# The first expert unit's tokens: gathered from token rows in DRAM instead of read back from scattered slots

## The edit

While attention runs, its output is also stored as token rows in a DRAM tensor `x_rows`, in 16 stores. Routing compares each token's slot with the numbers 0 to 255 (`hits`), and TensorE turns the hits into the token numbers of the first 256 slots. Two indirect DMAs gather those rows from `x_rows` straight into `x_in`. The 12 scatters stand in the expert block now; the load of the second unit and the first write of `y_out` wait for them. The low parts of w1 are VectorE's and those of w2 GpSimd's; in expert 0 VectorE makes all eight. `y_out` and the second buffer of low parts lie where `x_all` was.

```diff
-EARLY_PIECES = 4
+EARLY_PIECES = 2
 # attention, SyncE
+        def store_rows(pair):
+            b, at = divmod(pair * 2 * D, DM)
+            for half in range(2):
+                sp.wait_ge(s_norm, 4 * pair + 2 * half + 2)
+                c = b * T + 3 * half
+                sp.dma_start(x_rows.rearrange("(c p) d -> p c d", p=P)[:, c:c + 3, at:at + 2 * D],
+                             x_all[:, 3 * half:3 * half + 3, pair * 2 * D:(pair + 1) * 2 * D]).then_inc(s_rows, 16)
...
+            if pair >= 2:
+                store_rows(pair - 2)
+        for pair in range(NPAIRS - 2, NPAIRS):
+            store_rows(pair)
 # routing, SyncE
-        for r in range(EARLY_PIECES):
-            sp.wait_ge((s_wlv, s_wlp)[r % 2], r // 2 + 1)
-            load_piece(sp, w1, w2, stage, s_st, 1, r)
-        sp.wait_ge(s_sc, 16 * NC)
 # routing, GpSimd
-        pool.wait_ge(s_clear, 2 * 16 * (NHEADS // 2))
-        pool.wait_ge(s_pos, 1)
-        for c in range(NC):
-            b, t = divmod(c, T)
+        pool.wait_ge(s_rows, 2 * 16 * NPAIRS)
+        for j in range(2):
+            pool.wait_ge(s_first, j + 1)
             nc.gpsimd.indirect_dma_start(
-                out=x_slots, out_offset=bass.IndirectOffsetOnAxis(ap=pos[:, c:c + 1], axis=0),
-                in_=x_all[:, t, b * DM:(b + 1) * DM], in_offset=None).then_inc(s_sc, 16)
+                out=x_in[:, j, :], out_offset=None, in_=x_rows,
+                in_offset=bass.IndirectOffsetOnAxis(ap=first[:, j:j + 1], axis=0)).then_inc(s_xin0, 16)
 # routing, VectorE, behind the slots
+        for c in range(NC):
+            nc.vector.tensor_scalar(hits[:, c, :], route.slots[:], slot[:, c:c + 1], None, ALU.is_equal).then_inc(s_hits, 1)
+        dve.wait_ge(s_tok, 1)
+        for j in range(2):
+            nc.vector.tensor_scalar(first[:, j:j + 1], first_ps[:, j, 0:1], first_ps[:, j, 1:2], None,
+                                    ALU.add).then_inc(s_first, 1)
 # routing, TensorE
+        for c in range(NC):
+            pe.wait_ge(s_hits, c + 1)
+            for j in range(2):
+                last = nc.tensor.matmul(first_ps[:, j, :], hits[:, c, j * P:(j + 1) * P], route.token[:, c, :],
+                                        start=c == 0, stop=c == NC - 1)
+        last.then_inc(s_tok, 1)
 # experts, SyncE, prologue
-            load_x(0)
-            for r in range(EARLY_PIECES, NP):
+            for r in range(NP):
+                free_piece(0, r)
                 load_piece(sp, w1, w2, stage, s_st, 1, r)
             sp.wait_ge(s_xt, 1)
+            sp.wait_ge(s_sc, 16 * NC)
             load_x(1)
 # experts, GpSimd
-            for r in range(1, NP, 2):
+            for r in range(NP // 2, NP):
                 piece_low(pool, nc.gpsimd, s_wlp, e + 1, 1 - w, r)
+        pool.wait_ge(s_clear, 2 * 16 * (NHEADS // 2))
+        for c in range(NC):
+            b, t = divmod(c, T)
+            nc.gpsimd.indirect_dma_start(
+                out=x_slots, out_offset=bass.IndirectOffsetOnAxis(ap=pos[:, c:c + 1], axis=0),
+                in_=x_all[:, t, b * DM:(b + 1) * DM], in_offset=None).then_inc(s_sc, 16)
+        pool.wait_ge(s_wlp, NP // 2)
+        pool.wait_ge(s_sc, 16 * NC)
 # experts, VectorE
-            x_low(0)
+            for r in range(EARLY_PIECES, NP):
+                if r == NP // 2:
+                    x_low(0)
+                dve.wait_ge(s_wh, r + 1)
+                nc.vector.tensor_tensor(w_lo[0][:, r, :], stage[:, r, :], w_hi[0][:, r, :].bitcast(F32),
+                                        ALU.subtract).then_inc((s_wlv, s_wlp)[r // (NP // 2)], 1)
...
-                    piece_low(dve, nc.vector, s_wlv, e + 1, 1 - w, 2 * n)
+                    piece_low(dve, nc.vector, s_wlv, e + 1, 1 - w, n)
             x_low(g + 1)
             dve.wait_ge(s_out, 16 * g + 16)
+            dve.wait_ge(s_sc, 16 * NC)
 # experts, TensorE
-                pe.wait_ge(s_wh, NP * e + NP)
-                pe.wait_ge(s_wlv, NP // 2 * (e + 1))
-                pe.wait_ge(s_wlp, NP // 2 * (e + 1))
+                pe.wait_ge(s_wh, NP * e + NP // 2)
+                pe.wait_ge(s_wlv, NP // 2 * e + NP // 2)
...  # behind the up matmuls
+            if first:
+                pe.wait_ge(s_wh, NP * e + NP)
+                pe.wait_ge(s_wlp, NP // 2 * (e + 1))
```

More of the change, by code:

```diff
@@ L27 @@
 N_CONSTS = 20
-ROUTE_CONSTANTS = 19
+ROUTE_CONSTANTS = 24
 STICKY = -1.5 * 2.0 ** -23
@@ L69, in __init__ @@
         self.ones_b = sb("ones_b", [P, P], BF16)
+        self.slot_i = sb("slot_i", [P, UNIT], I32)
+        self.slots = sb("slots", [P, UNIT], BF16)
+        self.token_i = sb("token_i", [P, 2, NC], I32)
+        self.token = sb("token", [P, NC, 2], BF16)
 def routing_constants(nc, pool, route, ident, s_w, s_route):
@@ L82, in routing_constants @@
     done(nc.gpsimd.memset(route.resets[:], 1.0))
-    pool.wait_ge(s_route, 4)
+    done(nc.gpsimd.iota(route.slot_i[:], pattern=[[1, UNIT]], base=0, channel_multiplier=0))
+    done(nc.gpsimd.iota(route.token_i[:, 0, :], pattern=[[P, NC]], base=0, channel_multiplier=0))
+    done(nc.gpsimd.iota(route.token_i[:, 1, :], pattern=[[0, NC]], base=0, channel_multiplier=1))
+    pool.wait_ge(s_route, 7)
+    done(nc.gpsimd.tensor_copy(route.slots[:], route.slot_i[:]))
+    done(nc.gpsimd.tensor_copy(route.token[:].rearrange("p c k -> p k c"), route.token_i[:]))
     done(nc.gpsimd.tensor_scalar(route.e_rev[:], route.iota[:], -1.0, float(E), ALU.mult, ALU.add))
@@ L101, in routing_constants, with attention @@
     pool.wait_ge(s_route, ROUTE_CONSTANTS)
-def attention(nc, ctx, qT, kT, v, proj, x_all, ident, zeros, load_routing, s_w, route, clear):
+def attention(nc, ctx, qT, kT, v, proj, x_all, ident, zeros, load_routing, s_w, route, clear, x_rows, s_rows):
     def sb(name, shape, dt=F32):
@@ L580, in expert_weights @@
     w_hi = [sb(f"w_hi{n}", [P, NP, PIECE], F32R) for n in range(2)]
-    w_lo = [sb(f"w_lo{n}", [P, NP, PIECE], F32R) for n in range(2)]
+    w_lo = [sb("w_lo0", [P, NP, PIECE], F32R)]
     s_st = [sem(f"e_st{r}") for r in range(NP)]
@@ L598, in load_piece, with routing @@
     sp.dma_start(dst, src).then_inc(s_st[r], 16)
-def routing(nc, ctx, route, w1, w2, x_all, pos, gate, chunk_tab, x_slots, s_clear, weights):
+def routing(nc, ctx, route, w1, w2, x_rows, s_rows, x_in, s_xin0, pos, gate, chunk_tab, weights):
     def sb(name, shape, dt=F32):
@@ L626, in routing @@
     slot = sb("slot", [P, NC])
+    hits = sb("hits", [P, NC, UNIT], BF16)
+    first = sb("first", [P, 2], U32)
     expo = sb("expo", [P, NC, E])
@@ L634, in routing @@
     rank_ps = banks[:, 5, 0:E * NC]
+    first_ps = banks[:, 0:2, 0:2]
     count_ps = banks[:, 4, NC:NC + E]
@@ L639, in routing @@
     s_fresh = sem("r_fresh")
-    s_rows = sem("r_rows")
+    s_lines = sem("r_lines")
     s_srow = sem("r_srow")
@@ L646, in routing @@
     s_cnt = sem("r_cnt")
-    s_pos = sem("r_pos")
+    s_hits = sem("r_hits")
+    s_tok = sem("r_tok")
+    s_first = sem("r_first")
     s_dif = sem("r_dif")
     s_exp = sem("r_exp")
-    s_sc = sem("r_sc")
     block = ctx.enter_context(nc.Block())
@@ L669, in _ @@
         nc.gpsimd.tensor_scalar(new[:], keep[:, 0, :], -1.0, 1.0, ALU.mult, ALU.add).then_inc(s_keep, 1)
-        pool.wait_ge(s_clear, 2 * 16 * (NHEADS // 2))
-        pool.wait_ge(s_pos, 1)
-        for c in range(NC):
-            b, t = divmod(c, T)
+        pool.wait_ge(s_rows, 2 * 16 * NPAIRS)
+        for j in range(2):
+            pool.wait_ge(s_first, j + 1)
             nc.gpsimd.indirect_dma_start(
-                out=x_slots, out_offset=bass.IndirectOffsetOnAxis(ap=pos[:, c:c + 1], axis=0),
-                in_=x_all[:, t, b * DM:(b + 1) * DM], in_offset=None).then_inc(s_sc, 16)
+                out=x_in[:, j, :], out_offset=None, in_=x_rows,
+                in_offset=bass.IndirectOffsetOnAxis(ap=first[:, j:j + 1], axis=0)).then_inc(s_xin0, 16)
     @block.scalar
     def _(act):
-        act.wait_ge(s_rows, 1)
+        act.wait_ge(s_lines, 1)
         nc.scalar.copy(keep_row[:], rows[0]).then_inc(s_srow, 1)
@@ L711, in _ @@
         dve.wait_ge(s_srow, 1)
-        dve.wait_ge(s_rows, 2)
+        dve.wait_ge(s_lines, 2)
         nc.vector.tensor_tensor_scan(expert_row[:], keep_row[:], rows[1], 0.0, ALU.mult, ALU.add).then_inc(s_scan, 1)
@@ L733, in _ @@
         link(nc.vector.tensor_reduce(slot[:], rank[:].rearrange("p e c -> p c e"), AX.X, ALU.add))
-        nc.vector.tensor_copy(pos[:], slot[:]).then_inc(s_pos, 1)
+        for c in range(NC):
[4 more added lines that the diff above has]
+                                    ALU.add).then_inc(s_first, 1)
+        nc.vector.tensor_copy(pos[:], slot[:])
         nc.vector.tensor_copy(chunk_tab[:, 0, :], route.units[:, 1:E + 1])
@@ L744, in _ @@
         nc.vector.tensor_tensor(gate[:], chosen[:], expsum[:], ALU.mult)
-        for r in range(NP):
+        for r in range(EARLY_PIECES):
             dve.wait_ge(s_wh, r + 1)
```

(40 more changed lines are left out.)

## What the kernel has to compute

```python
# x: attention output, (2, 768, 512); w1 (8, 512, 1024); w2 (8, 1024, 512)
logits = einsum('bsd,de->bse', x, w_gate)
local_gate = sigmoid(einsum('bsd,de->bse', x, w_local))
for b in range(2):
    prev_e = -1
    for s in range(768):
        fresh_e = argmax(logits[b, s])
        e = fresh_e if s == 0 or local_gate[b, s] < 0.5 else prev_e
        prev_e = e
        p = softmax(logits[b, s])
        h = maximum(x[b, s] @ w1[e], 0.0)
        out[b, s] = p[e] * (h @ w2[e])
# then: theta = x @ w_theta; y = w_tok_r @ (x cos theta) + w_tok_i @ (x sin theta)
#       u = x + y; result = u + relu(u @ w_ch)
```

## Where the time went without the edit

| what | value |
|---|---|
| time, median of 3 runs | 701.87 us (701.21 to 703.61) |
| the profiled execution's own time | 702.36 us |
| its span in the profile | 700.5 us |
| mean granted TensorE clock | 0.958 |
| PE busy | 622.7 us (89% of the span) |
| DVE busy | 415.6 us (59%) |
| ACT busy | 349.9 us (50%) |
| POOL busy | 251.8 us (36%) |

### Profiler output for the unedited kernel

One profiled execution on the slowest core, in us unless ns is written; L12 is line 12 of the kernel. 1 busy time (PEld: TensorE's weight loads), 2 busy tenths in 40 slices (PEclk: granted clock), 3 DMA queues, 4 the chain that ended last, 5 costly groups with the idle time before them and its releaser, 6 DMA issues. The chain is left out here.

```text
span 700.5 us, 10307 instructions
## 1 busy us (share of the span) xinstructions
PE 622.7 (89%) x3677; PEld 494.6 (71%) x3678; DVE 415.6 (59%) x717; ACT 349.9 (50%) x524; POOL 251.8 (36%) x191
## 2 busy tenths in 40 slices
PE   3899999999999994049999999999468999999998
PEld 1666676666667762049998999899356888878886
DVE  6667777776777655506644664461268867833412
ACT  3767767677776763215543554351255765521200
POOL 5652706345270000806534653460245532200000
PEclk9999999999999997559999999999879999999999
DMA  9204260715336004877557755710452102331201
GB/s 296 80 2 127 107 224 10 233 32 203 102 133 229 35 1 180 335 264 241 198 207 258 246 188 207 258 32 31 140 191 106 31 1 90 118 123 32 105 30 61
DMA packets 50975, 96.09 MB, mean 137 GB/s; under 512 B 16624, under 2 KB 16624, under 8 KB 50928
## 3 DMA queue, kind: packets, MB, share of 16 engines
q1 hardware_dynamic: 48720, 88.38, 36.8%
q0 software_dynamic: 1920, 6.29, 2.5%
q10 hardware_dynamic: 288, 0.79, 0.3%
HBM read 69.23 MB, written 26.21 MB: 136 GB/s over the span
## 5 line engine op out<-in xcount | busy, mean ns | idle before, releaser
L365 DVE TENSOR_REDUCE scores<-scores 128x1 f32<-128x768 f32 x96 | 92.8, 966 | 41.9 <-PE scores L480 40.7
L881 POOL TENSOR_TENSOR w_lo<-stage,w_hi 128x1024 fp32r<-128x1024 f32 x28 | 85.2, 3061 | 86.0 <-ACT w_hi L876 86.0
L306 ACT COPY probs_t<-turned 128x768 f32<-128x768 f32 x96 | 76.7, 799 | 63.0 <-PE turned L489 62.7
L314 ACT ACTIVATE probs<-scores,bias,scale 128x768 f32<-128x768 f32 x96 | 95.4, 993 | 13.1 <-DVE bias L372 12.6
L489 PE MATMUL turned<-ident,probs 128*128 128x128 f32 x576 | 80.3, 276 | 5.1 <-ACT probs_t L306 5.1
L489 PEld LDWEIGHTS turned<-ident,probs 128*128 128x128 f32 x576 | 68.0, 142 | 14.3 <-issue 11.5
L970 PE MATMUL up<-xt_hi,w_hi 128*128 128x256 f32 x256 | 73.6, 287 | 2.0 <-DVE xt_lo L923 2.0
L970 PE MATMUL up<-xt_lo,w_hi 128*128 128x256 f32 x256 | 73.4, 287 | 0.0
L970 PE MATMUL up<-xt_hi,w_lo 128*128 128x256 f32 x256 | 73.4, 287 | 0.0
L501 PE MATMUL pv<-probs_t,v_in 128*64 128x384 f32 x384 | 72.3, 498 | 0.9 <-ACT probs_t L306 0.9
L480 PE MATMUL scores<-k_aug,q_aug 76*128 76x384 f32 x192 | 60.0, 394 | 7.6 <-DVE k_aug L358 5.1
(11 more groups left out here) (159 smaller groups left out, 1217.1 us busy)
## 6 DMA issues: line engine op xcount, KB each, us to landing
stage<-in_w SPq DMA_DIRECT2D x64, 512.0 KB, 4.9
x_slots<-zeros SPq DMA_DIRECT2D x7, 1024.0 KB, 8.5
y_slots<-zeros SPq DMA_DIRECT2D x7, 1024.0 KB, 10.4
wt_raw<-in_w_tok SPq DMA_DIRECT2D x9, 768.0 KB, 4.5
q_raw<-in_qT SPq DMA_DIRECT2D x16, 384.0 KB, 5.2
k_raw<-in_kT SPq DMA_DIRECT2D x14, 384.0 KB, 6.0
x_in<-x_slots SPq DMA_DIRECT2D x10, 512.0 KB, 5.9
y_slots<-y_out SPq DMA_DIRECT2D x8, 512.0 KB, 2.8
```

Source lines behind the costliest of these rows:

```text
L306: nc.scalar.copy(probs_t[j % 2][:, a, :, t % 3 * P:(t % 3 + 1) * P].rearrange("k (b n) q -> k b n q", b=2), turned[:, :, 0:HALF].rearrange ...
L314: nc.scalar.activation(probs[g % 3][:].rearrange("p (b n) -> p b n", b=2), scores[g % 2][:, :, 0:HALF], ACT.Exp, bias=bias[:, pair, a, t:t ...
L365: nc.vector.tensor_reduce(neg_max[g % 2], scores[g % 2][:, :, 0:HALF], AX.XY, ALU.max, negate=True).then_inc(s_neg, 1)
L881: name.tensor_tensor(w_lo[w][:, r, :], stage[:, r, :], w_hi[w][:, r, :].bitcast(F32), ALU.subtract).then_inc(done, 1)
```

## Measured

New time over old: 0.9899, so faster.

| what | before | after |
|---|---|---|
| time, median of 5 runs | 702.46 us (701.21 to 703.61) | 695.83 us (690.30 to 697.09) |
| the profiled execution's own time | 702.36 us | 690.30 us |
| its span | 700.5 us | 688.5 us |
| mean granted TensorE clock | 0.958 | 0.968 |

The ratio is 0.9899 (95% interval 0.9879 to 0.9918): 6.6 us faster (1.0%), where 15 (2.1%) were forecast. The profiled execution was the shortest of its five; the others took 694.8 to 697.1 us.

What follows compares the result with a forecast made beforehand. The prediction took one serial path from routing to the first expert unit, with TensorE idle, as the bound. Its sum was 701.9 - 15.8 (earlier first unit) + 1 (second unit's wait) = 687 us, range 683.5 to 692.

Steps and rivals of the forecast that it cites:

- The first unit would start 15.8 us earlier, at 293.2 us: Between routing and first expert unit: scatters leave the path, transposes start at 289.2 and up matmuls at 293.2, 15.8 us earlier.
- The twelve comparisons of slots: New on the path after routing: twelve 128x256 hit comparisons, estimated 0.25 to 0.35 us apiece, 3.5 us together.
- the gathers: New on the path before the transposes: two gathers, 3.2 us of issue with their start, about 2.4 to land.
- Copying the attention output to DRAM: End of attention: its last stores may add 0.4 us before the transposes.
- The second unit's tokens would come 1 us late: At unit 1: x_in, loaded after the scatters, lands at 312 to 315; TensorE wants it at 312; 1 us charged.
- All later units would stay bound by TensorE: Later expert units: stay bound by TensorE, fully busy from 340 to 490 us before the change; no time added.
- The forecast's rival, late low parts that hold up every unit by 2.5 us (704 us): Expert units: late GpSimd lows delay stage pieces, x_in and stores; seven waits, 17.5 us back, 704; slower given 0.03.
- The mixer was taken as unchanged: Behind the experts: the forecast's sum has no term for the mixer.

## Review

### Why the prediction was wrong: the start was right, the wait for the second unit's tokens was mis-sized

The kernel became 6.6 us faster (702.46 to 695.83 us, ratio 0.9899), and 15 were forecast. The main cause of the gain is what was forecast: TensorE no longer waits for twelve scatters before the first expert unit. The main cause of what is missing is that the second unit's tokens still wait for them: from the first up matmul to the second unit (unit 1; the first is unit 0) 2.5 to 6.6 us were lost, where 1 was charged. In a second trace of the changed kernel (696.83 us; the median is 695.83) the span is 9.3 us longer than the forecast has it: the wait and the clock behind it account for 5.6, an idle time at the start of unit 2 for 2.0, the mixer for 2.5, and the first unit's start was 0.9 better than forecast.

**The first unit would start 15.8 us earlier, at 293.2 us. Right.** It starts at 291.64 and 292.28 us in two traces of the changed kernel, 308.94 before: 16.7 to 17.3 us. The twelve comparisons of slots took 2.44 us, not 3.5, and the gathers were issued by 284.8 us, not 286.4. Against that, 2.9 us and not 2.4 passed until the transposes, and the profile names the entry into the expert block as their releaser, which was no term of the sum. Copying the attention output to DRAM cost nothing that shows: the slots are known at 278.0 and 278.8 us, and were at 278.7 before.

**The second unit's tokens would come 1 us late. This step failed.** The mechanism was named, and the load's 3.5 to 7.2 us as well; the term was too small. The sum had the scatters end at 305 and land at 308, and TensorE wanting the tokens at 312. TensorE wants them at 311.1 to 311.6, much as forecast. The scatters start at 288.4 to 289.1, not 287: GpSimd has issued the gathers by 284.8, but stands idle for 3.6 us until it enters the expert block. Their issue ends at 305.0 to 307.7, since one to three of them take about 2 us in place of 0.97. And the load of the tokens, which waits for them to land, is issued 4.5, 3.6 and 4.3 us behind that end in three traces, where the forecast took over the 2.6 of the kernel before. At that time the DMA engines' busy share is 1.04, and it was 0.76 before; eight weight pieces are issued beside the scatters. That these slow the landing is not tested. The load is issued at 309.5 to 312.0 and takes 3.6 to 3.9 us, so the tokens come at 313.4 to 315.8: the forecast's own bounds, 312 to 315, made a wait of up to 3 us, and it charged 1.

TensorE then stands idle for 1.8, 3.5 and 4.3 us in the three traces (the middle one with 24 idle matmuls added). The prediction counted only such idle time. Behind the longest wait TensorE's granted clock also fell from 1.00 to means of 0.65 and 0.78 over the next two stretches of 6 us (the lower level, 1.2 GHz, for part of them), which made it 6.6 us lost in all; where the wait was 1.8 or 3.5 us the clock stayed at 2.4 GHz and the loss was 2.5 and 3.2.

The Trainium skill, "SBUF — State Buffer", section "SBUF: two separate sides", says that GpSimd cannot write the descriptors of its DMAs while VectorE runs an operation in a mode that takes both ports of the pair they share. It says too that `tensor_tensor`, the subtraction that makes the low parts here, has no such mode. By that the low parts should not hold up a scatter. The measurement points the other way: before the change the three scatters of 1.96 us lie where VectorE makes the low parts of expert 0 (280.4 to 289.6 us), and after it those of 1.87 to 2.02 us all start in such a stretch. But others there take 0.97 to 1.4, and no run takes the low parts away, so the cause is not shown.

That the wait is a cause was tested by taking it away: with unit 1's tokens read straight from the token rows (so that it computes other tokens than it should), the stretch from first up matmul to unit 1 is 28.5 us, as before the change (28.6). But that kernel's median is 692.98 us, ratio 0.9886, against 0.9896 for the changed kernel on another chip: the intervals overlap, and the wait alone is not shown to give its microseconds back. With six of the twelve scatters left out (half of the tokens are zeros then) the wait is gone too, unit 1 is reached within 0.1 us of the same moment, and the median is 687.81 us (ratio 0.9814), 13.4 us faster than before. The 5.2 us between the two lie behind unit 1, in two stretches where the granted clock is 1.00 in the one and 0.72 and 0.50 in the other. A repeat of the first on another chip had the short mixer (690.11 us, one execution). So leaving out six scatters is shown to give back some 6 us (the ratios 0.9896 and 0.9814 differ by 0.0082, of 701 us); that it does so through TensorE's wait is shown up to unit 1; how much of the rest is due to the scatters, to the zeros or to where the clock happens to fall is open.

**All later units would stay bound by TensorE. Right from unit 2 on, wrong at its start.** From unit 2 to unit 7 it is 116.6 us before and after. But TensorE stands idle for 1.5 to 1.7 us at the start of unit 2, which costs 1.8 to 2.0 us, and for which the prediction had no term. A later or earlier start of GpSimd's low parts did not change it: with six scatters they start 5 us earlier, and it is 1.6 us all the same. Full DMA queues are not needed for such a gap either. The kernel before got a gap at that very place, of 4.1 us, when 24 matmuls of two columns, which is what the change adds to TensorE's program, were put where it idles (708.23 against 702.66 us, one execution); the DMA share from 354 to 360 us was 0.63 there, and 0.64 without the added matmuls. The Trainium skill, "Runtime: NRT & Kernel Launch", section "Instruction fetch mechanics", says that a taken branch whose target is not in the instruction memory's window stalls the engine until the target is fetched. Unit 2 is where the loop over the experts first jumps back, which fits. The traces list transfers of an "instruction" queue: in the kernel before with 24 matmuls one falls inside the gap, 1.5 us before TensorE goes on, but in the changed kernel they fall 3.4 us before the gap and 0.3 us behind it. So this agrees with the rule in the one kernel and does not show it in the other. And 24 further matmuls in the changed kernel left the gap at 1.6 us. What sets its size is open.

**The forecast's rival, late low parts that hold up every unit by 2.5 us (704 us). Did not happen.** Units 2 to 7 stand 23.3 us apart as before.

**The mixer was taken as unchanged. Not quite so.** From unit 7 to the end it takes 223.0 us before, and 224.0 and 225.5 in the two traces of the changed kernel. In the kernel whose second unit reads the token rows it was once 227.3 and once 223.6. Its start has idle times of 3 us, and behind them the granted clock falls in one execution and not in another. The changed kernel's own times spread over 6.8 us, against 2.4 before.

The range, 683.5 to 692, left this out: the sum had one number for the wait where three traces show a factor of nearly two and a half, and no term for the clock, for the start of unit 2 or for the mixer.

### What to carry to other kernels

When a long transfer is moved off the path of the first consumer, cost the second one with the same care: write down when it wants its data, when the transfer lands, and add the granted clock's fall behind the wait, which here turned 4.3 us of idle time into 6.6. Where other transfers were moved beside it, do not take over the time to landing that it had when it was alone: here 2.6 us became 3.6 to 4.5. If the margin is near zero, small variations of GpSimd's issue times go straight into the end time, so take a second trace before trusting the first. Where the program of an engine grows ahead of a loop, look at the loop's first jump back for idle time without a releaser; here it cost 1.8 to 2.0 us, and its cause is open.

### What the runs showed of the hardware that was not expected

- The same scatter instruction takes between 0.97 and 2.02 us, and which ones are slow varies from execution to execution: twelve took 16.6 us in one and 18.7 in another.
- An idle time of TensorE of 3.5 us left the granted clock at 1.00, one of 4.3 us was followed by the lower level; at the start of unit 2 idle times of 1.5 to 1.7 us left it at 1.00 in four traces, and behind 1.85 and 2.3 us it fell. The length of the idle time alone does not tell.
- Twenty-four matmuls whose results nobody reads, in an idle stretch, made the kernel before 5.6 us slower (one execution).
